# The experts' first product in three float32r products with standing tokens, w1 split once per expert

### Which function is being tuned?

```python
def _moe2_ref(x, w_gate, w_local, w1, w2):          # x (2,768,512), w1 (8,512,1024), w2 (8,1024,512)
    logits = np.einsum('bsd,de->bse', x, w_gate)
    local_gate = 1.0 / (1.0 + np.exp(-np.einsum('bsd,de->bse', x, w_local).squeeze(-1)))
    for b in range(B):
        prev_e = -1
        for s in range(S):
            fresh_e = int(np.argmax(logits[b, s]))
            if s == 0 or local_gate[b, s] < 0.5:
                e = fresh_e
            else:
                e = prev_e if prev_e >= 0 else fresh_e
            prev_e = e
            p = softmax(logits[b, s])
            h = np.maximum(x[b, s] @ w1[e], 0.0)
            out[b, s] = p[e] * (h @ w2[e])
```

### Which lines change?

The rows of a block are split into rows_hi and rows_lo after turning, and stand in the first product; w1_hi and w1_lo stream, 512 columns at a time. The result has tokens on partitions, so its relu is written as float32 (`hidden`), turned by TensorE (eight turns), and then copied as hidden_hi with the remainder hidden_lo. w1_hi and w2_hi have one buffer each; the low halves are written over the place of the loaded weights. w1 of the next expert is split when an expert's blocks are done, w2 when the last second product of the expert before is done, each once per expert. The output rows are weighed by ScalarE at the start of the next block.

```diff
 TensorE
             def turn_rows(b):
                 pe.wait_ge(rows_here, 16 * (b + 1))
-                wait_past(pe, rowsT_copied, b)
+                wait_past(pe, rows_lo_ready, 2 * b)
...
+            def turn_hidden(b, g):
+                pe.wait_ge(relu_ready, 2 * b + g + 1)
+                for f in range(4):
+                    mm = pe.transpose(turned_bank[g][:, f * P:(f + 1) * P], hidden[:, 4 * g + f, :], ident[:, :])
+                mm.then_inc(hiddenT_ready, 1)
             def block_of(b, e, r, first):
-                for part in w1_here[r]:
-                    pe.wait_ge(part, 16 * (PARTS // 2) * (e // 2 + 1))
-                pe.wait_ge(rowsT_copied, b + 1)
-                for f in range(FT):
+                for g in range(2):
+                    of_half = slice(g * F // 2, (g + 1) * F // 2)
                     for c in range(CT):
-                        mm = pe.matmul(banks[f // 4][:, (f % 4) * P:(f % 4 + 1) * P],
-                                       w1_sb[r][:, c, f * P:(f + 1) * P], rowsT[:, c, :],
-                                       start=(c == 0), stop=(c == CT - 1))
-                    if f % 4 == 3:
-                        mm.then_inc(hidden_ready, 1)
+                        if g == 0:
+                            if c % 2 == 0:
+                                pe.wait_ge(rows_lo_ready, 2 * b + c // 2 + 1)
+                            pe.wait_ge(w1_lo_ready, PARTS * e + c + 1)
+                        pe.matmul(banks[g], rows_hi[:, c, :], w1_hi[:, c, of_half], start=(c == 0), stop=False)
+                        pe.matmul(banks[g], rows_hi[:, c, :], w1_lo[r][:, c, of_half], start=False, stop=False)
+                        mm = pe.matmul(banks[g], rows_lo[:, c, :], w1_hi[:, c, of_half],
+                                       start=False, stop=(c == CT - 1))
+                    mm.then_inc(hidden_ready, 1)
+                turn_hidden(b, 0)
                 turn_rows(b + 1)
+                turn_hidden(b, 1)
                 pe.wait_ge(out_ready, b + 1)
-                pe.wait_ge(lo_split, PARTS * (first + 1))
-                for c in range(FT):
-                    if c % 4 == 0:
-                        pe.wait_ge(relu_ready, 2 * b + c // 4 + 1)
-                    pe.matmul(banks[4], hidden_hi[:, c, :], w2_hi[r][:, c, :], start=(c == 0), stop=False)
-                    pe.matmul(banks[4], hidden_hi[:, c, :], w2_lo[r][:, c, :], start=False, stop=False)
-                for c in range(FT):
-                    if c % 4 == 0:
-                        pe.wait_ge(low_ready, 2 * b + c // 4 + 1)
-                    mm = pe.matmul(banks[4], hidden_lo[:, c, :], w2_hi[r][:, c, :],
-                                   start=False, stop=(c == FT - 1))
+                for g in range(2):
+                    pe.wait_ge(hidden_hi_ready, 2 * b + g + 1)
+                    for c in range(4 * g, 4 * g + 4):
+                        if c % 2 == 0:
+                            pe.wait_ge(w2_lo_ready, PARTS * e + c // 2 + 1)
+                        pe.matmul(out_bank, hidden_hi[:, c, :], w2_hi[:, c, :], start=(c == 0), stop=False)
+                        pe.matmul(out_bank, hidden_hi[:, c, :], w2_lo[r][:, c, :], start=False, stop=False)
+                    pe.wait_ge(hidden_lo_ready, 2 * b + g + 1)
+                    for c in range(4 * g, 4 * g + 4):
+                        mm = pe.matmul(out_bank, hidden_lo[:, c, :], w2_hi[:, c, :],
+                                       start=False, stop=(c == FT - 1))
                 mm.then_inc(rows_done, 1)
 ScalarE
+            def split_w1(e, r):                                  # when an expert's blocks are done
+                for i in range(PARTS):
+                    act.wait_ge(w1_here[r][i % 2], 16 * (PARTS // 2 * (e // 2) + i // 2 + 1))
+                    split_w1_hi(r, i)
+            def split_w2(e, r, first):                           # as the next expert begins
...
+                act.wait_ge(rows_done, first + 1)
+                for i in range(PARTS):
+                    act.wait_ge(w2_here[r][i % 2], 16 * (PARTS // 2 * (e // 2) + i // 2 + 1))
+                    split_w2_hi(r, i)
+            def put_rows(b):
+                act.wait_ge(rows_done, b + 1)
+                act.wait_ge(tags_ready, b + 1)
+                act.activation(rows_out[:, :], out_bank, ACT.Copy, scale=tags[:, 0:1]).then_inc(out_ready, 1)
+            def block_of(b, e, r, first):
+                put_rows(b)
                 for g in range(2):
                     act.wait_ge(hidden_ready, 2 * b + g + 1)
-                    act.activation(hidden_hi[:, 4 * g:4 * g + 4, :], banks[g].rearrange("p (c n) -> p c n", c=4),
+                    act.activation(hidden[:, 4 * g:4 * g + 4, :], banks[g].rearrange("p (c n) -> p c n", c=4),
                                    ACT.Relu).then_inc(relu_ready, 1)
-                act.wait_ge(rowsT_ready, b + 2)
+                for g in range(2):
+                    act.wait_ge(hiddenT_ready, 2 * b + g + 1)
+                    act.activation(hidden_hi[:, 4 * g:4 * g + 4, :], turned_bank[g].rearrange("p (c n) -> p c n", c=4),
+                                   ACT.Copy).then_inc(hidden_hi_ready, 1)
+                act.wait_ge(hidden_ready, 2 * b + 2)
+                split_rows_hi(b + 1)
                 act.wait_ge(tags_read, b + 2)
                 load_rows(b + 2)
-                if not (isinstance(e, int) and e == NE - 1):
...
-                    for i in range(PARTS):
-                        act.wait_ge(w2_here[i % 2], 16 * (PARTS // 2 * (e + 1) + i // 2 + 1))
-                        split_hi(1 - r, i)
 VectorE
             def block_of(b, e, r, first):
...
+                read_tags(b + 1)
+                eng.wait_ge(rows_done, b + 1)
+                for g in range(2):
+                    eng.wait_ge(hidden_hi_ready, 2 * b + g + 1)
+                    eng.tensor_tensor(hidden_lo[:, 4 * g:4 * g + 4, :], turned_bank[g].rearrange("p (c n) -> p c n", c=4),
+                                      hidden_hi[:, 4 * g:4 * g + 4, :].bitcast(F32),
+                                      ALU.subtract).then_inc(hidden_lo_ready, 1)
+                split_rows_lo(b + 1)
+                eng.wait_ge(out_ready, b + 1)
                 eng.wait_ge(out_free, b + 1)
...
-                copy_rowsT(b + 1)
-                if not (isinstance(e, int) and e == NE - 1):
-                    for i in range(PARTS):
-                        split_lo(1 - r, i, PARTS * (b + 1))
-                eng.wait_ge(rows_done, b + 1)
-                eng.wait_ge(tags_ready, b + 1)
-                eng.tensor_scalar(rows_out[:, :], banks[4], tags[:, 0:1], None, ALU.mult).then_inc(out_ready, 1)
```

More of the change, by code:

```diff
@@ L81 @@
 CARRY_AT = 1
+W1_HI_AT = 6
 EXPERTS_AT = 2
@@ L119, in build @@
         w2_in_start = nc.sbuf_base
-        w2_in = sb("w2_in", [P, FT, DM])
+        w2_even = sb("w2_sb0", [P, FT, DM])
+        w2_lo_even = nc.alloc_sbuf_tensor_at("w2_lo0", [P, FT, DM], F32R, offset=w2_in_start)
         def top(name, shape, end, dt=F32):
@@ L140, in build @@
         w1_odd, start = top("w1_sb1", [P, CT, F], end)
-        w2_hi_odd, start = top("w2_hi1", [P, FT, DM], start, F32R)
-        w2_lo_odd, start = top("w2_lo1", [P, FT, DM], start, F32R)
+        w1_lo_odd = nc.alloc_sbuf_tensor_at("w1_lo1", [P, CT, F], F32R, offset=start)
+        w2_odd, start = top("w2_sb1", [P, FT, DM], start)
+        w2_lo_odd = nc.alloc_sbuf_tensor_at("w2_lo1", [P, FT, DM], F32R, offset=start)
         assert start >= gate_start
@@ L197, in build @@
         ctx = everything
+        w1_even_start = nc.sbuf_base
         w1_sb = [sb("w1_sb0", [P, CT, F]), w1_odd]
-        w2_hi = [sb("w2_hi0", [P, FT, DM], F32R), w2_hi_odd]
-        w2_lo = [sb("w2_lo0", [P, FT, DM], F32R), w2_lo_odd]
+        w1_lo = [nc.alloc_sbuf_tensor_at("w1_lo0", [P, CT, F], F32R, offset=w1_even_start), w1_lo_odd]
+        w2_sb = [w2_even, w2_odd]
+        w2_lo = [w2_lo_even, w2_lo_odd]
+        w1_hi = sb("w1_hi", [P, CT, F], F32R)
+        w2_hi = sb("w2_hi", [P, FT, DM], F32R)
         x_hi = nc.alloc_sbuf_tensor_at("x_hi", [P, CT, B, S], F32R, offset=queries_start)
@@ L212, in build @@
         hidden_lo = nc.alloc_sbuf_tensor_at("hidden_lo", [P, FT, P], F32R, offset=start + 4 * FT * P)
-        rowsT = nc.alloc_sbuf_tensor_at("rowsT", [P, CT, P], F32, offset=start + 8 * FT * P)
+        rows_hi = nc.alloc_sbuf_tensor_at("rows_hi", [P, CT, P], F32R, offset=start + 8 * FT * P)
+        hidden = nc.alloc_sbuf_tensor_at("hidden", [P, FT, P], F32, offset=w_start)
+        rows_lo = nc.alloc_sbuf_tensor_at("rows_lo", [P, CT, P], F32R, offset=w_start + 4 * FT * P)
+        assert FT * P + CT * P <= CT * DM
         rows_out = nc.alloc_sbuf_tensor_at("rows_out", [P, DM], F32, offset=start + 8 * FT * P + 4 * DM)
@@ L248, in build @@
         next_tags = sb("next_tags", [P, 2])
+        held_tags = sb("held_tags", [P, 2])
         tags = sb("tags", [P, 2])
@@ L317, in build @@
```

(132 more changed lines are left out.)

### Where does the old version spend its time?

How to read it: one execution, slowest core, us unless ns; L and a number is a source line. 1 busy time by engine, 2 the same in 40 slices (tenths; PEclk the granted TensorE clock), 3 DMA queues, 4 the chain that set the end, 5 groups by cost and what they waited for, 6 DMA issues and landing times.

```text
span 549.6 us, 10376 instructions
## 1 busy us (share of the span) xinstructions
PE 524.5 (95%) x3459; PEld 429.5 (78%) x3460; DVE 374.5 (68%) x682; ACT 279.6 (51%) x492; POOL 148.8 (27%) x138
## 2 busy tenths in 40 slices
PE   3999999999999999999999998999999999999994
PEld 1877667676777776658897787999999999999993
DVE  6886978788979797889986502574656555555552
ACT  3776767676767676676435211453433333333330
POOL 1387390918182733104001530000000001000000
PEclk9999999999999999999999999999999999999998
DMA  8624625252534116005914238337371455464741
GB/s 309 229 45 173 191 70 189 71 180 82 170 90 159 44 44 197 17 15 189 319 52 151 102 135 276 104 118 262 138 238 39 179 191 202 161 227 148 249 145 34
DMA packets 40584, 81.56 MB, mean 148 GB/s; under 512 B 5257, under 2 KB 13155, under 8 KB 40548
## 3 DMA queue, kind: packets, MB, share of 16 engines
q1 hardware_dynamic: 29296, 67.07, 36.6%
q10 hardware_dynamic: 9012, 7.74, 4.5%
q0 software_dynamic: 2240, 6.31, 3.0%
HBM read 66.47 MB, written 12.92 MB: 144 GB/s over the span
## 4 chain that ended last, share of the span: by engine, by line
PE 83%; DVE 6%; DMA 5%; ACT 2%; issue 2%; ACTq 0%; POOL 0%; SPq 0%; POOLq 0%; DVEq 0%
PE sq L1121 21%; PE misc L909 10%; PE pv L927 9%; PE pv L1134 5%; PE pv L1133 5%; PE pv L1138 5%; PE sq L898 3%; PE sq L899 2%; PE st L899 2%; PE st L898 2%; DVE prob L1232 1%; PE misc L1111 1%; DMA kk<-in_kkT 1%; DVE is_best L1211 1%; DMA shares<-by_query 1%
## 5 line engine op out<-in xcount | busy, mean ns | idle before, releaser
L1121 PEld LDWEIGHTS sq<-rowsT,w_sb 128*128 128x128 f32 x1024 | 116.7, 192 | 2.7 <-DVE rowsT L1444 1.5
L1121 PE MATMUL sq<-rowsT,w_sb 128*128 128x128 f32 x1024 | 117.0, 275 | 1.3 <-DVE rowsT L1444 1.3
L667 ACT ACTIVATE prob<-prob,row_min 128x768 f32<-128x768 f32 x96 | 89.4, 932 | 18.9 <-DVE prob L1232 18.5
L909 PEld LDWEIGHTS misc<-ident,prob 128*128 128x128 f32 x576 | 65.0, 141 | 34.2 <-issue 19.4
L909 PE MATMUL misc<-ident,prob 128*128 128x128 f32 x576 | 82.7, 277 | 6.1 <-DVE probT L1239 3.5
L1359 DVE TENSOR_TENSOR w_lo<-w_in,w_hi 128x1024 fp32r<-128x1024 f32 x64 | 74.4, 1220 | 6.0 <-ACT w_hi L791 5.6
L823 ACT ACTIVATE hidden_hi<-sq 128x512 fp32r<-128x512 f32 x32 | 19.2, 599 | 114.0 <-PE sq L1121 114.0
L1239 DVE COPY probT<-misc 128x384 f32<-128x384 f32 x96 | 53.3, 555 | 32.8 <-PE misc L909 32.7
L791 ACT ACTIVATE w_hi<-w_in 128x1024 fp32r<-128x1024 f32 x64 | 62.8, 1048 | 20.5 <-DMA w_in<-in_w 9.9
L927 PE MATMUL pv<-probT,v_tok 128*64 128x384 f32 x384 | 72.3, 498 | 0.7 <-ACT probT L659 0.7
L612 POOL DMA_INDIRECT out<-rows_out,tags x16 | 15.8, 985 | 203.1 <-DVE rows_out L1470 203.1
(11 more groups left out here) (216 smaller groups left out, 853.9 us busy)
## 6 DMA issues: line engine op xcount, KB each, us to landing
w_in<-in_w SPq DMA_DIRECT2D x32, 512.0 KB, 4.4
w_sb<-in_w SPq DMA_DIRECT2D x32, 512.0 KB, 3.4
qk<-in_qkT SPq DMA_DIRECT2D x8, 768.0 KB, 6.1
qq<-in_qqT SPq DMA_DIRECT2D x8, 768.0 KB, 4.3
kk<-in_kkT SPq DMA_DIRECT2D x8, 768.0 KB, 6.1
scattered<-blank SPq DMA_DIRECT2D x21, 257.0 KB, 6.3
rows_in<-scattered ACTq DMA_DIRECT2D x18, 257.0 KB, 4.0
v_tok<-in_v SPq DMA_DIRECT2D x16, 192.0 KB, 2.6
```

Source lines behind the costliest of these rows:

```text
L667: act.activation(p[:, :], p[:, :], ACT.Exp, scale=-1.0, bias=row_min[:, u % KEPT_MIN:u % KEPT_MIN + 1], accum_out=sums[k % 2][:, 2 * (j % ...
L909: mm = pe.transpose(misc[:, g, cols(j)], prob[u % KEPT][:, cols(3 * g + j)], ident[:, :])
L1121: mm = pe.matmul(banks[f // 4][:, (f % 4) * P:(f % 4 + 1) * P], w1_sb[r][:, c, f * P:(f + 1) * P], rowsT[:, c, :], start=(c == 0), stop=(c ...
```

### How long did it take before?

| | |
|---|---|
| median of 3 runs | 553.11 us (552.29 to 554.84) |
| profiled execution | 551.36 us, span 549.6 us, granted clock 0.997 |
| PE busy over the span | 95% |
| DVE, ACT, POOL busy | 68%, 51%, 27% |
| first product of the experts (L1121) | x1024, 117.0 us |
| second product (L1133, L1134) | x128 each, 51.5 and 50.1 us |
| split of w2 (L791 ACT, L1359 DVE) | x64 each, 62.8 and 74.4 us |

### What was predicted before the run?

TensorE was taken to bound the experts' stage without pausing. From 553.1 us, 12.5 gained, then 2.4 of hand-over, 2 at expert changes and 0.5 for the first rows added: 545.5 us, between 541 and 552.

### What happened to the run time?

Run time went down by 1.3%.

The changed kernel takes 545.25 us (median of 4 runs, 544.31 to 546.20) against 553.18 us of the kernel before beside it: ratio 0.9865, 95% interval 0.9847 to 0.9883, so 7.9 us less. The profiled execution (544.31 us, the fastest of the four) has a span of 542.6 us where the one before (551.36 us) had 549.6 us, at the same granted clock, 0.997.

What follows compares the result with a forecast made beforehand.

Steps and rivals of the forecast that it cites:

- the mechanism named: Experts' stage: TensorE never pauses and the chain of waits runs through it alone, so fewer matmul microseconds per block save time.
- 24 x 0.228 us for the first product, 0.78 us gained a block, 12.5 us in all: First product at the second's pitch: 5.48 us; block matmul 12.29 us with turns, 0.78 us less, 12.5 us over 16 blocks.
- Eight turns at 0.11 us, 0.88 us: Hidden block's eight added TensorE turns, priced like a row turn at 0.11 us: 0.88 us a block.
- 0.15 us of waiting a block for relu, turn and high copy: Hand-over before the second product, mostly covered by turns: 0.15 us of waiting a block, 2.4 us in all.
- The forecast's way to a slower kernel: Relu, turn and copy chain uncovered: about 1.3 us a block, 21 us against 12.5 gained, giving 561 us; slower: chance 0.08.
- the other two losses: Waiting for w1's split at seven expert changes, 2 us, and two splits for the first rows, 0.5 us.
- 0.3 us at each of seven changes of expert for the split of w1, 2 us: At expert changes, w1's last part comes later than TensorE wants it: some 0.3 us at each of seven, 2 us.
- the 14.7 us that were reckoned: Time into the block when w1's last split part arrives at an expert change; TensorE wants it at 12.3 + 2.1.
- 0.5 us ahead of the first block: Before the first block, the first rows go through two splits in place of one copy: 0.5 us.

### Why was the prediction right, and where its terms missed?

The time came out as forecast, 545.25 us where 545.5 was named (553.18 us before), and by the mechanism named: but for one pause TensorE is never idle in the experts' stage, so a block costs what its matmuls take. The sizes of its terms did not come out. The main cause is the first product: 64 float32 records of 128 columns took 7.14 us, 24 float32r matmuls of 512 columns take 5.60 us, 1.54 us less in each of 16 blocks. The hidden block's turns give back 0.91 us, and the second product is 0.10 us longer, which its first matmul behind the turns accounts for (0.35 us, not 0.23). That leaves 0.545 us a block, 8.7 us; one pause of 1.5 us takes the rest to 7.2 us by the traces; the medians differ by 7.9 us.

The alternative, that splitting w2 once per expert and not in every block made the kernel faster, falls. With those splits taken out of the kernel before, VectorE's busy time from 340 to 500 us went from 90.6 to 35.8 us, and the time stayed: 553.71 us, ratio 0.9994 (0.9973 to 1.0015); a block took 13.07 us as before.

Point by point:

- *24 x 0.228 us for the first product, 0.78 us gained a block, 12.5 us in all*: the step that missed. The matmuls follow each other after 0.233 us, and the block gained 0.545 us. Of the 0.235 us between them 0.12 is in the first product, 0.10 in the second, which was taken as unchanged, and the rest in the turns. The nearest row was at hand in the trace before: the output tiles of the stage ahead have the same form (float32r, 512 columns) and go at 0.233 to 0.235 us, as the chain of waits below shows, and 24 x 0.233 is 5.6 us. Taking the relu from the hidden block to the rows left the first product at 5.60 us; giving it the second's order brought the period to 12.47 us within an expert; exchanging the halves of w2 in the second product left its first half the slower one; and a first product took 5.60 us both with VectorE and ScalarE splitting beside it at a DMA share of 0.84 and with VectorE doing nothing at 0.13. Why the pitch differs is not known.
- *Eight turns at 0.11 us, 0.88 us*: 0.91 us. Without them, and with relu straight into hidden_hi, a block took 11.51 us and the kernel 531.84 us: with the slower matmul behind them they give back 1.02 us, two thirds of the 1.54 us.
- *0.15 us of waiting a block for relu, turn and high copy*: TensorE waited for none of them. The rows' turns stand between the two halves of the hidden turns, and together with the hidden block's own turns they cover relu and the first high copy. Only the 0.12 us of the opening matmul, which vanished with the turns, might be called hand-over. The forecast's way to a slower kernel, 1.3 us a block uncovered, did not come about (its sum, 553.1 + 21 - 12.5, is 561.6 us, and 564 with the other two losses).
- *0.3 us at each of seven changes of expert for the split of w1, 2 us*: six changes cost nothing and the last 1.46 us, by another cause. At an ordinary change the split began 504.28 - 496.33 = 7.95 us into the block, where about 9 was assumed, and the last part was there at 510.01 us, 0.8 us before TensorE's first matmul with it (510.79). (The rows used for the lag of the low halves have 1.8 us, not the 1.6 named; the 14.7 us that were reckoned follow with 1.8.) At the last change the expert has a single block, and VectorE's split of w1 queues behind a copy of tags that waits for the output store; that store had been pushed back because ScalarE splits w2 before it writes the output rows, and it took 5.53 us where the median store takes 2.8. With the copy moved to GpSimd the pause is gone (543.53 us, all periods 12.52 us), although w1 is split as in the changed kernel. With relu moved from the hidden block to the rows, the same store was released 1.29 us sooner, and the pause was 1.29 us shorter.
- *0.5 us ahead of the first block*: none. From the start of the first turn of rows to the first matmul it was 333.07 - 331.12 = 1.95 us before and 333.26 - 331.41 = 1.85 us after.

So too large a gain (12.5 for 8.7 us) met too large a loss (4.9 for 1.5 us): that the sum came within 0.3 us is luck, while the direction and the mechanism are not. The chain of waits of the kernel before, 306 to 309 us, over an output tile of the stage ahead: from 306.16 eight matmuls take 1.88 us and the next four 0.93.

```profile
306.16 0.24 PE st L1038
...
308.04 0.93 PE sq L1051 x4
308.97 0.24 PE st L1038
```

A float32 matmul of 128 columns took 7.14 / 32 = 0.223 us, two records, while one float32r matmul of 512 columns took 0.233 us: per column the first costs 3.8 times as much. The Trainium skill, page "FP8 and Floating Point Precision", section "TensorE Precision Notes", says that true float32 goes through the array in four passes, high and low parts by each other; by that rule, three products in place of four would save a quarter. The trace agrees nearly: 5.60 against 7.14 us is 22% less.

### What carries over to other kernels?

Writing a float32 product as three float32r products was worth 22% of it here. The result came out with the other index on partitions, and the turns took two thirds of the gain back: price such turns first, with the pitch of matmuls of the same form in the same trace. The hand-over between engines was free here, as TensorE had independent work to put between (the next block's turns, 0.44 us). When an engine's queue mixes a wait for a store with work that TensorE wants soon, look at the shortest case, here an expert with one block, and give that wait to the engine that issued the store.

### What did the runs show of the hardware that was not expected?

- Matmuls of the same size and type at granted clock 1.00 followed each other after 0.2268 us (second half of the second product), 0.2306 (its first half) or 0.2333 us (first product), block after block. It did not follow the standing values or the place of w2; the first product's did not follow the load on VectorE and DMA, and followed the order in part: with rows_lo last, the eight matmuls with rows_hi took 0.2275 us each in the first half and 0.231 in the second, the four with rows_lo 0.2325.
- The first matmul behind a group of turns of the hidden block took a step of 0.35 us, while the one behind the turns of the rows alone took 0.23 us.
- Four turns of 128x128 float32 took 0.44 us, 0.11 us each (0.47 us for the second four of the hidden block), with a record of 273 ns apiece. The Trainium skill, page "TensorE: Matmul & The Clock Gate", section "Part 4: PE-mode transpose", gives about 275 ns for one in a kernel's context (for bf16): the record's length agrees, and in a row they overlap.
- The indirect store of 128 rows ahead of the last change of expert was released after 5.5 us in the changed kernel and after 4.2 us in the one with relu moved, which has the same instructions; the median of a kernel's 16 stores landed 2.8 and 2.7 us after issue.
